# Rational layer: temporaries freed by the quotient's pass, the activation tile signalled on its own semaphore

### What is the reference?

```python
def _moe2_ref(x, w_in, w_out, a, b):
    h = x @ w_in
    h2 = h * h
    h3 = h2 * h
    P = a[0] + a[1] * h + a[2] * h2 + a[3] * h3
    Q = 1.0 + np.abs(b[0]) * np.abs(h) + np.abs(b[1]) * h2
    g = P / (Q + 1e-06)
    return g @ w_out
```

### Which lines change?

The quotient's pass (L868) now signals `t2_free`, on which ScalarE waits before it writes the temporaries again; the last pass (L874) signals `hid2_ready`, a semaphore that was declared and unused, and PE's `out2` waits on that. `t2_free` also orders L872 behind L868, so `chain` counts one less for each slice. The passes, their order and the buffers are the same.

```diff
             def hidden2(b, s, u):
                 m = b * FT2 + s
-                c = m * 5 + C1
+                c = m * 4 + C1
...
                 dve.wait_ge(h2_free, m + 3)
                 nc.vector.scalar_tensor_tensor(out=p, in0=p, scalar=coef[:, 0:1], in1=d, op0=ALU.add,
-                                               op1=ALU.mult).then_inc(chain, 1)
-                dve.wait_ge(chain, c + 4)
+                                               op1=ALU.mult).then_inc(t2_free, 1)
+                dve.wait_ge(t2_free, m + 3)
                 dve.wait_ge(w_o_free, m + (NBLK * FT1 + 1))
                 nc.vector.tensor_scalar(hid[:, u, HI], p, -1.0, None, ALU.mult).then_inc(chain, 1)
-                dve.wait_ge(chain, c + 5)
+                dve.wait_ge(chain, c + 4)
                 nc.vector.scalar_tensor_tensor(out=hid[:, u, LO], in0=p, scalar=-1.0,
                                                in1=hid[:, u, HI].bitcast(F32), op0=ALU.mult,
-                                               op1=ALU.subtract).then_inc(t2_free, 1)
+                                               op1=ALU.subtract).then_inc(hid2_ready, 1)
...
-                pe.wait_ge(t2_free, m + 3)
+                pe.wait_ge(hid2_ready, m + 1)
```

### What did one profiled run look like?

How to read it: one execution, slowest core, us unless ns; L and a number is a source line. 1 busy time by engine, 2 the same in 40 slices (tenths; PEclk the granted TensorE clock), 3 DMA queues, 4 the chain that set the end, 5 groups by cost and what they waited for, 6 DMA issues and landing times.

```text
span 708.1 us, 9816 instructions
## 1 busy us (share of the span) xinstructions
PE 656.4 (93%) x3288; PEld 521.5 (74%) x3288; DVE 446.5 (63%) x629; ACT 334.9 (47%) x657; POOL 295.0 (42%) x237
## 2 busy tenths in 40 slices
PE   5788889999999999999999989999999999999985
PEld 3576677888888888888888867777777777777763
DVE  5588775222234222243222399999999999899995
ACT  4487464223223223232223387776665555655552
POOL 5244354444444444444444467776422222222220
PEclk9999999999999999999999999999999999999999
DMA  7779478300000000000000500000100000100001
GB/s 203 168 227 242 117 205 302 145 0 0 0 0 1 0 0 0 0 0 0 0 0 0 207 1 0 1 1 0 60 0 1 0 1 0 60 1 0 1 0 59
DMA packets 44906, 35.50 MB, mean 50 GB/s; under 512 B 19792, under 2 KB 38224, under 8 KB 44368
## 3 DMA queue, kind: packets, MB, share of 16 engines
q1 hardware_dynamic: 44880, 35.13, 16.2%
HBM read 31.98 MB, written 3.15 MB: 50 GB/s over the span
## 4 chain that ended last, share of the span: by engine, by line
PE 44%; DVE 25%; issue 19%; ACT 4%; POOL 3%; DMA 2%; DVEq 1%; POOLq 0%; SPq 0%; ACTq 0%
PE psum L1006 9%; PE psum L1007 9%; PE psum L1008 9%; DVE arena L864 7%; PE psum L979 4%; PE psum L980 4%; PE psum L981 4%; DVE psum L868 3%; DVE hid L872 3%; DVE arena L861 3%; DVE arena L856 3%; POOL arena L501 2%; ACT arena L561 2%; DMA raw<-in_moe_w_out 2%; DVE top L751 2%
## 5 line engine op out<-in xcount | busy, mean ns | idle before, releaser
L793 DVE TENSOR_TENSOR arena<-psum,arena 128x512 f32<-128x512 f32 x36 | 24.9, 691 | 189.7 <-PE psum L1008 189.7
L501 POOL TENSOR_TENSOR arena<-arena 128x512 f32<-128x512 f32 x48 | 71.6, 1492 | 167.9 <-ACT arena L643 167.8
L445 POOL TENSOR_TENSOR w_in<-raw,w_in 128x1024 fp32r<-128x1024 f32 x36 | 86.4, 2400 | 71.8 <-ACT w_in L553 71.8
L1006 PE MATMUL psum<-xh,w_in 128*128 (+1 forms) x288 | 112.6, 391 | 0.9 <-POOL w_in L445 0.9
L1008 PE MATMUL psum<-xh,w_in 128*128 (+1 forms) x288 | 112.1, 389 | 0.0
L1007 PE MATMUL psum<-xl,w_in 128*128 (+1 forms) x288 | 112.1, 389 | 0.0
L1086 PE MATMUL psum<-w2o_high,hid 128*128 128x512 f32 x192 | 79.8, 416 | 23.3 <-DVE hid L874 21.9
L595 ACT CAST w_o<-raw 128x512 fp32r (+1 forms) x36 | 22.3, 623 | 126.8 <-PE psum L981 126.2
L445 POOL TENSOR_TENSOR w_o<-raw,w_o 128x512 fp32r<-128x512 f32 x36 | 46.4, 1291 | 85.6 <-ACT w_o L595 85.6
L1069 PE MATMUL psum<-xh,w2i_high 128*128 128x512 f32 x192 | 74.9, 390 | 2.0 <-DVE psum L858 2.0
L864 DVE SCALAR_TENSOR_TENSOR arena<-arena 128x512 f32<-128x512 f32 x48 | 75.2, 1566 | 1.7
(11 more groups left out here) (92 smaller groups left out, 1253.8 us busy)
## 6 DMA issues: line engine op xcount, KB each, us to landing
raw<-in_moe_w_out SPq DMA_DIRECT2D x2, 3072.0 KB, 12.0
arena<-in_v SPq DMA_DIRECT2D x24, 192.0 KB, 3.9
arena<-in_moe_w_in SPq DMA_DIRECT2D x1, 4096.0 KB, 14.2
raw<-in_moe_w_gate SPq DMA_DIRECT2D x4, 768.0 KB, 5.8
raw<-in_moe_w_val SPq DMA_DIRECT2D x4, 768.0 KB, 5.9
out<-y SPq DMA_DIRECT2D x12, 256.0 KB, 2.1
raw<-in_q SPq DMA_DIRECT2D x5, 512.0 KB, 4.1
raw<-in_v SPq DMA_DIRECT2D x4, 512.0 KB, 4.5
```

What stands on the lines that cost most here:

```text
L445: nc.gpsimd.tensor_tensor(dst[LO], src, dst[HI].bitcast(F32), ALU.subtract).then_inc(lo_done, 1)
L501: nc.gpsimd.tensor_tensor(tmp[:, 1, u], tmp[:, 1, u], tmp[:, 0, u], ALU.mult).then_inc(d_ready, 1)
L1006: mm(bank, wh, xh[:, m, tok], start=(m == 0), stop=False)
```

### What were the times without the change?

| | |
|---|---|
| median of 3 runs | 707.29 us (706.8 to 710.34) |
| the profiled execution | 710.25 us, span 708.1 us |
| PE busy | 656.4 us (93%) |
| VectorE (DVE) busy | 446.5 us (63%) |
| ScalarE (ACT) busy | 334.9 us (47%) |
| GpSimd (POOL) busy | 295.0 us (42%) |
| mean granted TensorE clock | 0.995 |
| 515 to 560 us (rational layer): PE, DVE, ACT, POOL busy of 45 us | 42.22, 42.17, 26.18, 11.94 |

### What was predicted before the run?

VectorE was taken to set the pitch, 6.12 us in each of 48 slices; half of each order gave 707.3 + 1.5 - 1 = about 708 us. Predicted 708.0 us, 8 times in 10 between 700 and 712 us.

### What happened to the run time?

The kernel now needs 1.2% more time.

The changed kernel takes 716.9 us (median of 4 runs, 716.3 to 718.64), the kernel before 708.07 us beside it (706.8 to 710.34). The ratio is 1.0125, interval 1.0091 to 1.0159: about 8.8 us slower (31 runs of the kernel before beside the experiments have a median of 708.42 us, which makes it 8.5 us). The profiled execution took 716.3 us with a span of 714.2 us.

A forecast was written before the change was run, and what follows sets the result against it.

The forecast's parts named there:

- the pitch of 6.12 us: Rational layer, 48 slices: VectorE sets 6.12 us each, with PE idle only 0.38 us of it.
- one collision with L501: VectorE's reciprocal pass L864 takes 1.67 us beside GpSimd's L501, 0.69 us otherwise: 0.98 us a slice.
- gains only about 0.35 us: ScalarE's L641 also needs PE's hidden tile, done at 597.66, so it starts about 0.35 us earlier, not 1.6 us.
- each order one half: L501 and L861 arrive within hundredths of a microsecond; L861 first keeps 6.12 us, GpSimd first costs; half of each.
- a loss of 0.13 us: If GpSimd's L501 comes first, VectorE's L864 ends at 601.8 instead of 601.67.
- the half: PE shares half of the loss when GpSimd comes first, leaving 0.065 us a slice.
- the 1 us given back at the end: Drain of the last block, where PE's tile is early: may save 1 us.
- about +3 us in 45 slices: Rational layer with GpSimd first: 0.065 us a slice over 45 slices; weighted by half, +1.5 us.
- the other order: L861 before GpSimd's L501: GpSimd and L864 wait as before, the pitch stays 6.12 us.
- the same sum: Whole kernel: 707.3 + 1.5 - 1 = about 708 us.
- its start: The 707.3 us from which the prediction's sum for the whole kernel begins.
- The rival: L861 and L864 finish before GpSimd starts; PE sets the pitch, 0.38 us in 45 slices, 690 us; called less likely.

### Why was the prediction wrong?

**The main cause of the outcome.** The kernel became 8.8 us slower because in the first token block GpSimd now blocks VectorE twice in each slice instead of once. Released earlier, ScalarE lets GpSimd's denominator pass (L501) start before VectorE's first reciprocal pass (L861) instead of after it, so L861 waits; and GpSimd's next instruction, the low cut of the output weights (L445), which used to run behind VectorE's second reciprocal pass (L864), now starts before L864, which waits as well. L864 took 1.67 us before and takes 1.67 us still; L861 went from 0.69 us to 1.05 and 1.47 us by turns. A slice of that block went from 6.12 to 6.69 us and the block from 99.90 to 107.09 us, which is 7.2 of the 8.8 us. With ScalarE's late wait put back in all blocks the kernel took 708.56 us, and with it put back in the first block of 512 tokens alone 708.74 us, against 708.42 us of the kernel before beside them. With the cut shortened to 8 columns, which leaves the low part of these weights out of the product, the new kernel took 709.45 us, while the same shortening moved the old kernel to 708.58 us only.

**What sets the pace.** The prediction said that VectorE sets the pitch of 6.12 us and that one collision with L501 costs it about 1 us. That held. With L501 shortened to 8 columns, which leaves the rest of the denominator out, L861 and L864 took 0.68 and 0.69 us in blocks 2 and 3, VectorE came down to 5.14 us a slice until it had caught up with PE, and the kernel took 675 us.

**What the earlier signal gives.** The prediction said that ScalarE's first pass (L641) gains only about 0.35 us, since it also waits for PE's hidden tile. The wait was right: it is ended by PE in the new profile, for 79.8 us in all against 5.1 us before, and in one slice L641 starts at 597.64, 0.43 us before PE's first output matmul (L1086), where it used to start with it. The size was a little low: the prediction's own times give 598.08 - 597.66 = 0.42 us, or 0.38 us with the 0.04 us that L641 starts after the modelled end of the tile. With L501 short, the kernels with the early and with the late release took 675.07 and 674.84 us.

**Who comes first.** The prediction saw that L501 and L861 would start within hundredths of a microsecond of each other and gave each order one half. On the chip GpSimd was first, and L861 waited, in 38 of the 48 slices. For that case it computed a loss of 0.13 us, of which PE would take one half, so 0.065 us a slice. Blocks 2 and 3 show 6.18 - 6.12 = 0.06 us, and as a sum 0.70 us for both blocks, with the 1 us given back at the end that it also named. That the size fits is in part luck, as no reason was given for the half: once the order had settled in blocks 2 and 3, GpSimd was 0.12 us ahead on average and not 0.03, so L861 took 1.72 us on average, and VectorE bore the whole 0.05 to 0.06 us over the old 1.67.

**The step that failed** is the one that carried this price to all slices: "about +3 us in 45 slices". The collision in that first block was taken for the same as in the others. It isn't: there L445 stands right behind L501 on GpSimd, and the order that lets L501 win lets the cut win too. The rise there was 0.57 us a slice, nine times the term, 7.2 us in the block. The timeline of the kernel before shows that cut start at 460.92, inside L864's 459.84 to 461.51, on GpSimd's next turn; the prediction asked what L501 would meet when it moved and not what came behind it. With 7.2 us in the first block, 0.7 us for the others and no discount for the other order, the same sum gives 715 us (707.3 + 7.9). Most of what is then missing to 716.9 us is its start: 31 runs of the kernel before, taken later, have a median of 708.42 us.

**The rival** that VectorE might get clear of both and PE set the pace at 690 us did not come about. The size was off too: PE's own pace is 5.44 us a slice, not 5.74, because the 0.38 us of idle time before a matmul is counted from the modelled end of the one before. That end lies 0.39 us after its start, while matmuls in a row start 0.23 us apart, which adds 0.16 us; and the matmul after the slice's first L1086 starts 0.34 us behind it and not 0.23, which adds 0.11 us. Together these are 0.65 of the 0.68 us.

The Trainium skill, page "SBUF — State Buffer", section "Who interferes with whom", says that a VectorE instruction with two SBUF inputs contends with a GpSimd instruction that reads SBUF, that the port pair which they share is an exclusive lock, and that issue order decides who blocks. The traces agree with the lock and with the order down to 0.02 us: L861 and L864, both with two operands in SBUF, end 0.55 us after GpSimd's instruction however early they started, and that instruction keeps its 1.29 us. The 0.55 us is less than the 0.69 us that they take alone, so the records do not show the whole of the pass held back. VectorE's quotient pass (L868), with one of its two inputs in PSUM, stays at 0.76 us in all 48 slices, also where GpSimd's cut of the other weights runs beside it.

### What carries over to other kernels?

Before a signal is moved earlier, list what each released engine will run, up to the end of its burst, and lay all of it over the timeline of the engine that sets the pace: the second instruction of the burst may do the harm. Do that for each phase of the loop by itself, as a phase with extra background work has other neighbours. And check the last wait of the released engine first; here its other input came 1.2 us after the new signal and 0.4 us before the old start, so there was little to win, and the order of two other engines to lose.

### What did the runs show that was not expected?

The order of two nearly simultaneous starts decides sharply. Over the slices of the changed kernel, of the one with the late wait in block 1 alone and of the one with the short cut, the start of L861 less that of L501 and the two durations were (worked out from the timelines, us):

```
L861 - L501    L861            L501
-0.33          0.69            1.51     L861 first
-0.05          0.68            1.79
 0.00          0.69            1.84
 0.01          0.68            1.85
 0.02          0.68 or 1.82    1.85 or 1.29
 0.03          1.81            1.30     L501 first
 0.16          1.68            1.29
 0.39          1.46            1.30
```

Where L861 wins it is not slowed, nor is L501 where that wins; L861 as the loser ends 0.54 to 0.56 us after L501, and the switch lies at 0.02 us. Nothing was seen in between, so a shift of a few hundredths puts 1.1 us on L861 and takes 0.56 us off L501, as far as GpSimd's records can be trusted.

The granted clock of the drain differs from profile to profile and moves the span by more than a microsecond. Windows over the last 14 us (columns: stretch, its length, then busy us of PE, its weight loads, VectorE, ScalarE and GpSimd with counts, granted clock, DMA share, GB/s), first the kernel before, then the one with the late wait put back in all blocks:

```profile
694.10:700.10 6.00, 3.02 (x12) 2.17 (x12) 5.60 (x9) 0.00 (x0) 0.00 (x0) 1.00 0.00 0
700.10:708.10 8.00, 4.58 (x12) 3.11 (x12) 0.29 (x1) 2.34 (x4) 0.00 (x0) 0.79 0.35 131
```

```profile
690.70:696.70 6.00, 3.62 (x10) 2.56 (x9) 5.50 (x9) 1.04 (x2) 0.00 (x0) 0.75 0.00 0
696.70:704.70 8.00, 4.39 (x17) 2.94 (x16) 1.70 (x3) 2.35 (x4) 0.00 (x0) 0.93 0.35 131
```

In both, PE waits for VectorE in the last slices, and the mean granted clock drops under 1.00, a stretch at the lower of the two levels (1.2 GHz) within it, where matmuls start 0.43 us apart instead of 0.23. In the first kernel PE had been idle for 2.13 us, and the drop falls on the last output matmuls (0.79). In the second it had been idle for 2.38 us, and the drop falls on the output matmuls of the slice before the last, in the shade of VectorE's last passes (0.75, then 0.93). From the end of the last VectorE pass to the end of the span it is 7.7 us in the first and 6.1 us in the second. So 1.6 of the 3.4 us between their spans, 708.1 and 704.7 us, lie in a stretch that differs in the clock and not in the edit's passes. The changed kernel has 7.7 us there too, so the clock is no part of its loss.
